# Feature projections of a linear attention: from split products of two heads to plain fp32 products of one head in each row half

## What was changed

A projection becomes plain fp32 products: 64 rows (one head's dimension), 128 stationary tokens, 128 moving weight columns. The two heads of a block use rows 0 to 63 and 64 to 127 and write to two PSUM banks, out of three. A step now holds one head of four blocks instead of two heads of two blocks, so that the consumers of a step (accumulation, numerators, normalisation) are re-indexed. The splits on ScalarE and GpSimd go. GpSimd builds the row one-hots of token tiles 0 to 11 (before, VectorE). The buffers of K and Q go from 4 to 6 and from 3 to 4, and the first loads are reordered. The bank `ke` becomes part of `kt`, one bank of `iv` part of `nd`.

```diff
-    KSTEPS = UNITS * CH // 2
+    BLOCKS = 4
+    KP = UNITS * CH // BLOCKS
+    KSTEPS = 2 * KP
+    PJ = 3
+    EARLY = LAST - 1
-    KR = 4
-    A_SLOT, B_SLOT, C_SLOT = 6, 0, 8
-    QR = 3
+    KR = 6
+    A_HIGH, B_SLOT, C_SLOT = 16, 0, 8
+    QR = 4
...
-            pj = [a(f"pj{i}", [P, 4, FT]) for i in range(2)]
+            pj = [a(f"pj{i}", [P, 4, FT]) for i in range(PJ)]
...
-                ke = b("ke", [P, 512])
+                ke = kt[:, 0, 0, :]
...
             def load_k(i):
                 if i >= KR:
-                    sp.wait_ge(k_split, i - KR + 1)
+                    sp.wait_ge(projected, (i - KR + 1) * THIRD)
...
         def _(pool):
-            def k_low(i):
-                pool.wait_ge(k_hi, i + 1)
-                nc.gpsimd.tensor_tensor(kl[:, i % KR], kr[:, i % KR], kh[:, i % KR], ALU.subtract).then_inc(k_split, 1)
-
-            def q_low(t):
-                pool.wait_ge(q_hi, t + 1)
-                nc.gpsimd.tensor_tensor(ql[:, t % 2], qr[:, t % QR], qh[:, t % 2], ALU.subtract).then_inc(q_split, 1)
...
+            def rows_early(r, first, end):
+                pool.wait_ge(placed, r + 1)
+                for t in range(first, end):
+                    one = nc.gpsimd.tensor_scalar(row_b[:, t, :], c_row[:, :], rowf[:, t:t + 1], None, ALU.is_equal)
+                one.then_inc(early_rows, end - first)
...
-                    if i == 0 and s >= 2:
-                        pe.wait_ge(centred, s - 1)
-                    into = pj[s % 2][:, 2 * i:2 * i + 2].rearrange("p h n -> p (h n)")
-                    nc.tensor.matmul(into, high, wbh[:, :], start=True, stop=False)
-                    nc.tensor.matmul(into, low, wbh[:, :], start=False, stop=False)
-                    if s == 0 and i == 0:
-                        pe.wait_ge(w_lo, 1)
-                    nc.tensor.matmul(into, high, wbl[:, :], start=False, stop=True).then_inc(projected, 1)
+                    if j == 0 and m:
+                        pe.wait_ge(centred, 2 * m - 1)
+                    for h, rows in enumerate(SIDES):
+                        last = nc.tensor.matmul(pj[(2 * m + h) % PJ][:, j, :], tokens[rows, :], wb[rows, :],
+                                                start=True, stop=True)
+                    last.then_inc(projected, 1)
...
                 if m < KP + T:
-                    project(2 * m)
-                    project(2 * m + 1)
+                    project(m)
...
             def centre(s):
-                dve.wait_ge(projected, 2 * s + 2)
-                nc.vector.tensor_reduce(mx[:, s % 2, :], pj[s % 2][:, :, :], X, ALU.max, apply_absolute_value=True
+                dve.wait_ge(projected, BLOCKS * (s // 2 + 1))
+                nc.vector.tensor_reduce(mx[:, s % 2, :], pj[s % PJ][:, :, :], X, ALU.max, apply_absolute_value=True
                                         ).then_inc(maxed, 1)
...
-                    for i in range(first, end, 3):
-                        if s == 2 * min(placed + i // 3 - first // 3 + 1, KP + T) + 1:
-                            rows(i, min(i + 3, end))
+                        if r == EARLY:
+                            rows(first, end)
```

More of the change, by code:

```diff
@@ L39, in strided, with program @@
     return bass.AP(start.tensor, start.offset, [start.ap[0]] + [list(d) for d in dims])
-def program(nc, kx, qx, v, w_bd, emb_bd, tau, w1, w2, wx, xd, ys, tags, out):
+def program(nc, kx, qx, v, w_phi, emb_bd, tau, w1, w2, wx, xd, ys, tags, out):
     UNITS, THIRDS, _, TT = kx.shape
@@ L46, in program @@
     HD = v.shape[-1]
-    FT = w_bd.shape[1] // 2
+    FT = w_phi.shape[1]
     E, D, FF = w1.shape
@@ L150, in program @@
                 til0_b = a("til0_b", [P, T, 2], BF16)
+                one_f = a("one_f", [P, P])
+                wb = a("wb", [P, FT])
+                kts = a("kts", [P, 2, 2, FT])
+                qr = a("qr", [P, QR, KD, P])
+                a("up_to_tiles", [P, 564])
+                vs = a("vs", [P, CH, 2 * VC])
+                vm = a("vm", [P, 2, 2, VC])
+                xo = a("xo", [P, XO, 4, 2, VE])
                 sq = a("sq", [P, D])
-                wbd = a("wbd", [P, 2 * FT])
-                wbh = a("wbh", [P, 2 * FT], F32R)
-                qr = a("qr", [P, QR, KD, P])
                 cen = a("cen", [P, 2, 4, FT])
-                wbl = a("wbl", [P, 2 * FT], F32R)
-                one_f = a("one_f", [P, P])
-                kts = a("kts", [P, 2, 2, FT])
                 kvs = a("kvs", [P, UNITS, 2, 2, 2 * VE])
@@ L247, in program @@
                 rk = b("rk", [P, 512])
-                iv = [b("iv", [P, 512]), rk]
+                iv = [nd[:, 1, :], rk[:, :]]
         with ExitStack() as ctx:
@@ L259, in program @@
             yt = a("yt", [P, KD, P])
[L263 to L266, removed]
+        w_in, emb_in, tau_in, ident_set, consts_set, pads_set, ones_set = (
+            sem(n) for n in ("w_in", "emb_in", "tau_in", "ident_set", "consts_set", "pads_set", "ones_set"))
+        emb_sq, emb_sums, emb_norm, scale_set = (
+            sem(n) for n in ("emb_sq", "emb_sums", "emb_norm", "scale_set"))
         emb_scaled = sem("emb_scaled")
@@ L272, in program @@
         q_in = [sem(f"q_in{i}") for i in range(QR)]
-        k_hi, q_hi, order_set = (sem(n) for n in ("k_hi", "q_hi", "order_set"))
+        order_set = sem("order_set")
         x_in = [sem(f"x_in{i}") for i in range(XO)]
-        k_split, q_split, projected, maxed, centred, turned, k_exp, q_exp, kv_acc, kv_copied, kt_done, kt_copied = (
-            sem(n) for n in ("k_split", "q_split", "projected", "maxed", "centred", "turned", "k_exp", "q_exp",
+        projected, maxed, centred, turned, k_exp, q_exp, kv_acc, kv_copied, kt_done, kt_copied = (
+            sem(n) for n in ("projected", "maxed", "centred", "turned", "k_exp", "q_exp",
                              "kv_acc", "kv_copied", "kt_done", "kt_copied"))
@@ L283, in program @@
                              "onehots_set"))
-        inverted, source_set, hot0_set, ranked0, moved0, rows_set, first_inverted, first_source = (
-            sem(n) for n in ("inverted", "source_set", "hot0_set", "ranked0", "moved0", "rows_set", "first_inverted", "first_source"))
+        inverted, source_set, hot0_set, ranked0, moved0, rows_set, placed, early_rows, first_inverted, first_source = (
+            sem(n) for n in ("inverted", "source_set", "hot0_set", "ranked0", "moved0", "rows_set", "placed",
+                             "early_rows", "first_inverted", "first_source"))
         slot_free = sem("slot_free")
@@ L308, in x_columns, with summed_up @@
             return strided(xo[:, t % XO, 0, 0, E + 1:E + 2], (2 * VE, HEADS // 2), (1, 2 * HD))
+        def summed_up(chunk):
+            return 2 * BLOCKS * (chunk // BLOCKS) + BLOCKS + chunk % BLOCKS + 1
         def fetch(engine, n, part, expert=None):
@@ L333, in load_v @@
                 if u:
-                    sp.wait_ge(kv_acc, (i - THIRDS + 1) * THIRD)
+                    sp.wait_ge(kv_acc, summed_up((i - THIRDS + 1) * THIRD - 1))
                 chunks = slice(c3 * THIRD, (c3 + 1) * THIRD)
@@ L345, in load_q @@
                 if t >= QR:
-                    sp.wait_ge(q_split, t - QR + 1)
+                    sp.wait_ge(projected, BLOCKS * (KP + t - QR + 1))
                 sp.dma_start(qr[:, t % QR], qx[t]).then_inc(q_in[t % QR], 16)
@@ L366, in _ @@
             load_k(0)
-            sp.dma_start(embd[:, :, :], emb_bd).then_inc(emb_in, 16)
             load_k(1)
-            sp.dma_start(taus[:, :], tau.partition_broadcast(P)).then_inc(tau_in, 16)
             load_k(2)
             load_v(0)
+            sp.wait_ge(ones_set, 2)
+            load_v(1)
             load_k(3)
-            sp.wait_ge(ones_set, 2)
+            sp.dma_start(taus[:, :], tau.partition_broadcast(P)).then_inc(tau_in, 16)
             thirds = UNITS * THIRDS
             for i in range(thirds):
[L376 to L379, removed]
+                if i + 4 < thirds:
+                    load_k(i + 4)
+                if i + 2 < thirds:
+                    load_v(i + 2)
                 if i in (5, 7):
@@ L463, in constants @@
                                         ).then_inc(consts_set, 1)
[L465 to L474, removed]
+            def rows_early(r, first, end):
[3 more added lines that the diff above has]
+                one.then_inc(early_rows, end - first)
+            constants()
+            for c in range(WC):
+                weight_low(0, c)
             for t in range(T):
-                if t + 1 < T:
-                    q_low(t + 1)
                 if B_SLOT + 1 <= t < B_SLOT + 1 + WC:
@@ L481, in _ @@
                     weight_low(2, t - C_SLOT - 1)
+                for r in range(EARLY):
+                    first, end = RANKED[r]
+                    for i in range(first, end, 3):
+                        if t == min(end + 4 + (i - first) // 3, T - 1):
+                            rows_early(r, i, min(i + 3, end))
             def gather_tiles(first, last):
```

(148 more changed lines are left out.)

36 lines of the change are left out of this document (2 added, 34 removed).

## The computation

```python
def phi(x):                                   # x: 4 x 8 x 576 x 64, w_phi: 64 x 128
    proj = np.einsum('bhsd,df->bhsf', x, w_phi)
    proj = proj - np.max(np.abs(proj), axis=-1, keepdims=True)
    return np.concatenate([np.exp(proj), np.exp(-proj)], axis=-1)
q_p, k_p = phi(q), phi(k)
kv = np.einsum('bhsf,bhsd->bhfd', k_p, v)
z = np.sum(k_p, axis=2)
num = np.einsum('bhsf,bhfd->bhsd', q_p, kv)
den = np.einsum('bhsf,bhf->bhs', q_p, z)[..., None] + 1e-06
x = num / den
# then: tokens as 2304 x 512; 8 experts (512 -> 1024 -> 512), one per token by
# argmax of normalised logits; then h = max(x@w1, x@w2, x@w3), out = h @ w_out
```

## The kernel as it stood

| What | Before |
|---|---|
| Time, median of 3 runs | 811.49 us (810.98 to 813.16) |
| Profiled execution, its own time | 813.7 us |
| Its span | 812.0 us |
| TensorE busy in the span | 790.2 us |
| Window 20 to 60 us (K): busy PE / DVE / ACT / POOL | 38.20 / 23.90 / 33.06 / 22.01 us of 40 |
| Window 100 to 140 us (Q): the same | 38.74 / 36.12 / 31.07 / 20.27 us of 40 |
| Window 140 to 180 us (Q, end): the same | 36.15 / 37.32 / 26.53 / 14.99 us of 40 |
| Granted TensorE clock, 0 to 180 us | 1.00 |

### One profiled run, no edit

The page is one execution under the profiler, slowest core; times in us unless marked ns, Lnnn a source line. Parts: engine busy times, 40 slices in busy tenths (PEclk is TensorE's granted clock), DMA queues, the critical chain, the costliest instruction groups (busy, mean ns, idle before and its releaser), DMA issues.

```text
span 812.0 us, 16736 instructions
## 1 busy us (share of the span) xinstructions
PE 790.2 (97%) x6392; PEld 713.0 (88%) x6392; DVE 357.9 (44%) x697; ACT 262.0 (32%) x527; POOL 300.3 (37%) x277
## 2 busy tenths in 40 slices
PE   8999999988999999999999999999999999999996
PEld 7899998977888888888888889999989999899994
DVE  6566689997444454454454353221312213122120
ACT  7796777752212235222222400111111211112111
POOL 4462354515785469845544971000010000100001
PEclk9999999999999999999999999999999999999998
DMA  5747264315681367233244420201010010100000
GB/s 143 236 129 232 81 186 141 94 54 162 244 255 41 119 233 261 89 131 129 119 139 160 181 66 25 69 27 40 14 52 27 27 39 13 52 0 13 27 1 39
DMA packets 54405, 82.98 MB, mean 102 GB/s; under 512 B 9088, under 2 KB 30720, under 8 KB 53568
## 3 DMA queue, kind: packets, MB, share of 16 engines
q1 hardware_dynamic: 39712, 39.12, 15.6%
q10 hardware_dynamic: 10608, 31.59, 10.9%
q0 software_dynamic: 4016, 11.29, 4.2%
HBM read 65.98 MB, written 16.01 MB: 101 GB/s over the span
## 4 chain that ended last, share of the span: by engine, by line
PE 90%; DMA 3%; DVE 2%; ACT 2%; issue 2%; SPq 1%; POOLq 0%; ACTq 0%; DVEq 0%
PE up L815 9%; PE up L817 9%; PE up L816 9%; PE hp L757 6%; PE hp L759 6%; PE yp L784 6%; PE hp L758 6%; PE yp L782 6%; PE yp L783 6%; PE nd L638 4%; PE kv L586 3%; PE ht L767 3%; PE op L833 2%; PE op L831 2%; PE op L832 2%; PE qt L620 2%
## 5 line engine op out<-in xcount | busy, mean ns | idle before, releaser
L441 POOL TENSOR_TENSOR w<-raw,w 128x512 fp32r<-128x512 f32 x144 | 181.4, 1291 | 81.9 <-ACT w L951 81.8
L951 ACT CAST w<-raw 128x512 fp32r<-128x512 f32 x144 | 80.9, 622 | 187.7 <-DMA raw<-w 161.0
L525 POOL DMA_INDIRECT out<-os_,tag_s x18 | 17.5, 972 | 298.1 <-ACT os_ L1053 298.1
L1423 DVE TENSOR_TENSOR m<-up,m 128x384 f32<-128x384 f32 x36 | 20.1, 558 | 174.3 <-PE up L817 174.3
L815 PE MATMUL up<-yh,w 128*128 128x384 f32 x288 | 96.8, 336 | 0.0
L817 PE MATMUL up<-yh,w 128*128 128x384 f32 x288 | 96.4, 335 | 0.0
L816 PE MATMUL up<-yl,w 128*128 128x384 f32 x288 | 96.3, 334 | 0.0
L1038 ACT COPY m<-up 128x384 f32<-128x384 f32 x36 | 17.4, 482 | 210.6 <-PE up L817 210.6
L757 PE MATMUL hp<-w,xh 128*128 (+1 forms) x200 | 80.8, 404 | 1.3 <-DVE xl L1301 1.3
L782 PE MATMUL yp<-w,hh 128*128 (+1 forms) x200 | 80.5, 402 | 0.0
L759 PE MATMUL hp<-w,xh 128*128 (+1 forms) x200 | 78.6, 393 | 0.0
(11 more groups left out here) (227 smaller groups left out, 1631.7 us busy)
## 6 DMA issues: line engine op xcount, KB each, us to landing
raw<-w ACTq DMA_DIRECT2D x24, 1024.0 KB, 7.1
raw<-w SPq DMA_DIRECT2D x8, 1024.0 KB, 7.5
ys<-yo SPq DMA_DIRECT2D x25, 256.0 KB, 3.0
raw<-wx ACTq DMA_DIRECT2D x6, 1024.0 KB, 6.0
kr<-kx SPq DMA_DIRECT2D x24, 192.0 KB, 3.6
vs<-v SPq DMA_DIRECT2D x24, 192.0 KB, 3.9
qr<-qx SPq DMA_DIRECT2D x18, 256.0 KB, 3.7
xd<-xo SPq DMA_DIRECT2D x18, 256.0 KB, 2.7
```

The source lines that it names most:

```text
L441: nc.gpsimd.tensor_tensor(half(m, LO)[:, cols], fetched(m)[:, cols], half(m, HI)[:, cols], ALU.subtract).then_inc(w_low, 1)
L951: nc.scalar.copy(half(n, HI)[:, cols], fetched(n)[:, cols]).then_inc(w_hi, 1)
```

## On the chip

Run time stayed within half a per cent, down by 0.37%.

The changed kernel takes 809.53 us (median of 14 runs, 807.06 to 813.4) against 812.72 us before in the same sessions (14 runs, 810.81 to 816.38): a ratio of 0.9963, 95% interval 0.9945 to 0.9981. It is 3 us faster; 14 were forecast.

What follows compares the result with a forecast made beforehand. In the first 177 us TensorE sets the pace at first, VectorE later. Savings of 6 us in K, 1 at the start, 1 in early and 6 in later Q rounds make 14: 798 us, range 789 to 810.

Steps and rivals of the forecast that it cites:

- The row halves overlap: Projections: row halves pair, 128 columns take about 58 ns each, 0.93 us a round, 0.45 less than before.
- The strongest rival: Projections: row halves don't overlap, a round's passes take 1.7 us, about 820 us in all; slower was given 0.12.
- The saving a round: Projections in a round: 0.93 us in place of 1.38, so 0.45 us less.
- The K stage: 18 K rounds save at most 8 us; ScalarE fills some to about 3.8 us, loads hold others: 6 us.
- the start: Start of the kernel: the first split goes, saving 1 us.
- The early Q rounds: Seven early Q rounds: centring starts 0.24 us later, the period falls only to about 4.45 us, saving 1 us.
- The row tiles: Eleven later Q rounds: VectorE loses twelve row tiles at 0.45 us, 5.4, and some queueing: 6 us saved.
- The rest: Everything behind 180 us: nothing changes.

## Afterwards

### Why the prediction missed: the saving on TensorE was real, and V loads took it back

The main cause is the load of V in the K stage. The change shortens a round of projections by 0.49 us (1.58 to 1.09), but each part of V may be loaded only once its buffer has been read, a few microseconds before it is needed again, and TensorE then stood waiting. With more buffers for V, whose loads are then issued earlier, and nothing else changed, the kernel took 800.7 us in place of 809.5, and the K stage ended at 76.9 us in place of 85.5. That kernel is called the one with early V below.

**The row halves overlap: right.** The prediction assumed that two heads on 64 rows each run side by side, at 58 ns a pass of 128 columns, 0.93 us a round (its own rows, 34 ns for 73 columns, give 60 ns). The 16 passes start 59 ns apart on average, in pairs with 0.11 us from pair to pair; up to the start of the next kind of product the block takes 1.09 us, 68 ns each. Full-row transposes of 128 columns take 0.13 to 0.15 us each in the same kernel (eight in 1.02 to 1.19 us), so passes one after another would have taken some 2.1 us by that estimate. The Trainium skill, "TensorEngine Tiling (Array Packing)", section Key Properties, says that different tiles can execute weight loads and products in parallel. With this the trace agrees. The strongest rival, halves that don't overlap and about 820 us, falls with it.

**The saving a round: right where no transposes stand ahead.** 0.45 us was forecast from 1.38 us before and 0.93 after; it was 0.49 from 1.58 and 1.09. Both figures left out about 0.2 us at the edges of a block, and the difference hides it. Where four transposes stand right ahead of the projections, the time from the first of them to the first projection grew (0.41 to 0.58 us), and the two blocks together gave 0.30 us. The prediction priced the block alone. That is so in seven of the 18 K rounds and in every Q round.

**The K stage: wrong.** The step that failed is "ScalarE's exponentials, weight copies and savings then fill some rounds to about 3.8 us, and loads still hold others up, so 6", with 1 more for the start: 7 us. It measured 2.2 (first Q transpose at 87.7, then 85.5 us), in one profile each; the same K code ended at 84.6 to 89.8 us in three. Both halves of the step were off. ScalarE held no round: with early V, rounds of 3.7 and 3.95 us, and one of 3.1 us, were TensorE's products back to back. And the loads were taken for a small remainder, though their lead is a count of rounds and shrinks with them. With three buffers TensorE waited 5.0 us for V and its middle block up to 90 us, against none before, and 1.2 us for a load of K. It had 6.3 us without a product between 20 and 76 us (2.8 before), and ran at a mean granted clock of 0.89 of 2.4 GHz from 70 to 86 us, which by an estimate is 1.8 us more. With early V the stage ended 10.9 us before the old one. Eleven rounds at 0.49 us and seven at 0.30 are 7.5 of them; the rest fits the earlier first accumulations (0.8 us) and the old kernel's own idle time (2.8 us against 0.3).

The kernel and its trace show two things that can make the load late, and no run here separates them. A step now holds one head of four blocks, so that a buffer of V is released only by the second step of a round, while the next buffer is read by the first. And the rounds got shorter around a load that takes 2.5 to 7.7 us (median 3.8) from issue to landing, in a stage that also takes in four weight loads of 1 MB. What is shown is that it was the time of issue, not bandwidth: the same bytes, issued earlier, brought the waits to 0.3 us, with loads as long as before (median 3.9 us). Four buffers for V alone, with the middle block still in one and loaded later in the queue, moved the wait to that block (5.1 us) and left the stage at 85.7 us.

**The early Q rounds: wrong.** They were to fall from 4.62 to 4.45 us, and rose to 4.77. The prediction saw the coarser hand-over (VectorE starts a round's centring only after all its projections), and priced it as a start 0.24 us later. It didn't add up the loop that this closes: the second group of transposes 0.66, projections 1.12, two centring steps and the logits between them, with their hand-overs 2.99 us, 4.77 in all. The old kernel with that wait alone went to 5.04 to 5.08 us a round and became 2.4 us slower. The changed kernel with the projections issued between the two groups of transposes, which opens the loop, ran rounds of 4.67 us and a Q stage 1.8 us shorter. Even so its rounds were no shorter than the old ones: what the projections gave went into the two groups of transposes (1.17 us up to what follows them, in place of 0.85 for one group) and into numerators whose second half waits for ScalarE's exponential (2.41 us in place of 2.18). Neither order that was run came near 4.45 us.

**The row tiles: wrong size.** Twelve tiles at 0.45 us and "some of their queueing", 6 us, were credited to GpSimd's taking them. Put back on VectorE they lengthened the Q stage by 1.2 us (98.6 to 99.8). The 0.45 us comes from one group of three tiles, which took 1.35 us because its first tile took 0.96; the five other groups of the old kernel took 0.67 us each, 0.22 a tile, as they did when put back. Twelve tiles are thus 2.7 us of VectorE's time and not 5.4, and the rounds had room for more than half of that; no queueing on top of it shows. The later rounds stayed long: 5.04 us on average before, 4.87 in the changed kernel, 4.70 with the loop opened. Together the Q stage gave 1.7 us of the 7 forecast.

**The rest: right within what can be seen.** Nothing changed behind the attention. The time from the first expert product to the end was 624.0 us before and 622.1 after, but 622.2 to 624.5 among six variants with the same code there. The mean granted clock between 190 and 215 us was 0.96 in the profile before and 1.00 in that of the changed kernel.

So the forecast's direction held, and its size failed on two stages: in the profiles 5 us short in K and 5 in Q. Early V gives back more than K's share; of Q's share the open loop gives back 1.8 us, and the rest lies in prices that were too high, above all the 6 us for row tiles whose move gave 1.2.

### What to carry to other kernels

When a round gets shorter, list everything whose lead is counted in rounds, above all loads into buffers that are released and read again by it, and ask whether the lead in microseconds still covers the longest load, not the median one. Then walk the loop that passes through the slower engines and back, hand-overs included, with each wait as coarse as the new code has it: a stage whose period is that loop gains nothing from a shorter product outside it, and a row of "no waits" before the change doesn't show how near it was. A partial cure can leave the time as it was and only rename the wait; look at the stage's end, not at the row that vanished. And take a price from all the rows of its kind and not from one: here one group of row tiles in six took twice as long as the others, and a block of products took back a third of its saving where transposes stood ahead of it.

### What the runs showed of the hardware that wasn't expected

A short wait can cost TensorE more than itself. In the changed kernel the longest V wait, 1.9 us before 74.56 us, was followed by a block of 16 passes that took 2.01 us in the chain of waits where the others take 1.09, and the mean granted clock was 0.91 from 70 to 90 us. In the kernel with the projections issued between the transposes the same stretch of the same K code had a wait of 2.0 us and a clock of 0.83, and the stage ended 4.3 us later. In the kernel with the row tiles on VectorE a wait of 1.6 us in the same place was followed by no fall: the clock was 1.00 from 70 to 90 us. The clock has two levels, 1.2 and 2.4 GHz, and these means are a mixture. The Trainium skill, "TensorE: Matmul & The Clock Gate", section What's actually happening, has the clock throttled by default and released by activity; by that rule a pause can be paid for afterwards, and the trace of the changed kernel agrees. What this does to the spread between runs isn't shown: it was 6.3 us in 14 runs of the changed kernel, 1.0 us in 4 runs of the one with early V, and 3.1 us in 4 runs of the one with early V and the projections moved as well.

The step from transposes to the new projections is a slow one. Four fp32 transposes start over 0.38 us from first to last in both kernels, and eight in a row over 0.82. But the first split product of full rows started 0.03 us behind the last transpose, and the first plain fp32 product in row halves 0.20 us behind it. Why isn't shown.
